# The carried state's part of a chunked attention as 64x64 tiles instead of full-array products

## The chip, the cores and the metric

One core of a Trainium2 chip runs the whole kernel. The metric is the device time of one execution in microseconds (us). The median of three timed runs is 383.86 us (382.5 to 383.86). TensorE is the matrix engine, VectorE, ScalarE and GpSimd are the elementwise engines, SyncE issues DMAs. A "bank" is one of eight banks of PSUM, the memory that TensorE writes.

## The reference, cut to what matters

Three stages follow each other: a gated recurrent attention, a token and channel MLP, and a gated MLP. Only the first is touched.

```python
for t in range(S):                      # S = 768, B = 2 batches, H = 8 heads, D = 40
    m_new = max(f_gate[t] + m, i_gate[t])
    f_stab, i_stab = exp(f_gate[t] + m - m_new), exp(i_gate[t] - m_new)
    C = f_stab * C + i_stab * outer(v[t], k[t])      # D x D for each batch and head
    n = f_stab * n + i_stab * k[t]
    y[t] = sigmoid(o_gate[t]) * (C @ q[t]) / max(abs(n . q[t]), 1)
```

## The kernel before, in words

The attention is computed in six chunks of 128 tokens. Inside a chunk the recurrence becomes a masked product of queries and keys; what came before the chunk is held in a state of 40 x 41 numbers for each of the 16 pairs of batch and head (41 because the normalizer n is carried as one more column). The contribution of that state to the chunk's 128 tokens is called INTER.

The heads of a chunk are worked on in four groups of four (group g holds pairs 4g to 4g+3). For each group TensorE makes the exponents (L1016, L1019) and the scores (L1022) in `exponents_scores`; ScalarE turns the exponents into Dx (L609); VectorE multiplies scores and Dx into Pr (`weighted`, L785); TensorE multiplies Pr with v in `sums` (L1036). EXPO, SCORE and Pr have two buffers, used in turn.

TensorE's order in a chunk c, written out by hand, is: sums(0); the update of the state ("gains", L1047 for batch 0 and L1048 for batch 1); exponents and scores of group 2; sums(1); exponents and scores of group 3; INTER (L1056); sums(2); exponents and scores of group 0 of chunk c+1; sums(3); exponents and scores of group 1 of chunk c+1. The last chunk has no next one.

VectorE's order in a chunk is: a quarter of the sigmoid (reciprocal, L827); Pr of group 1; the new state SD (`update`, L796); another quarter; Pr of group 2; two quarters; Pr of group 3; INTER times its decay into carry (L803); hs for batch 0 (L811); Pr of group 0 of the next chunk; hs for batch 1; the denominators (L818 to L823). After the last chunk VectorE itself finishes the output of the stage (L364 to L370); for the chunks before, GpSimd does, after rden.

q and k lie transposed in SBUF: batch 0 in partitions 0 to 39 and batch 1 in partitions 64 to 103 (BOFF = 64, KP = 104). The state buffer SD has room for both batches in its columns, and is zero where a row's batch and a column's batch differ. So one product over 104 rows gives both batches at once, 128 tokens by 2 x 64 columns for one head:

```python
    INTER = pq[:, :].rearrange("p (h b e) -> p h b e", h=H, b=B)      # L66, two banks
            pe.wait_ge(state_ready, c + 1)                            # L1054
            for h in range(H):
                ins = pe.matmul(INTER[:, h, :, :], qp[j][0:KP, h, :], SD[j][0:KP, h, :, :], ...)
            ins.then_inc(inter_ready, 1)
```

In f32 each such product appears in the trace as two weight loads and two MATMUL instructions, called passes here. `sums` and the gains are written in halves already: their outputs go to partitions 0 to 63 and 64 to 127 of a bank, each half from all 128 rows.

The first four chunks run in a loop of two iterations with two chunks each, the last two are written out.

Of the kernel before, what the change touches and what calls it, by code (L numbers as in the profile page):

```python
# [23 lines left out]
B, H, S, D = 2, 8, 768, 40  # L24
# [5 lines left out]
BOFF = 64  # L30
KP = BOFF + D
# [20 lines left out]
def build(nc, qT, kT, kn, vn, on, ig_d, fg_d, w_tok1, w_tok2, w_ch1, w_ch2, w_in, g_ln, w_sgT, b_sg, w_out, out):  # L52
    ctx = ExitStack()

    def sem(name):
        return ctx.enter_context(nc.semaphore(name))

    def enter(stack, name, shape, dt=F32):
        return stack.enter_context(nc.sbuf_tensor(name, shape, dt))
# [3 lines left out]
    pq = ctx.enter_context(nc.psum_tensor("banks67", [P, 1024], F32))  # L63

    EXPO, SCORE, HEAD = pb[0:2], pb[2:4], pb[4:6]
    INTER = pq[:, :].rearrange("p (h b e) -> p h b e", h=H, b=B)  # L66

    WIDE, TOKB = pb[0:3], pb[3:6]
    TURN = [pq[:, 0:512], pq[:, 512:1024]]
# [23 lines left out]
    qp = [enter(att, f"qp{j}", [P, H, L]) for j in range(2)]  # L93
# [6 lines left out]
    SD = [enter(att, f"SD{j}", [P, H, B, VW]) for j in range(2)]  # L100
# [95 lines left out]
    state_ready = sem("state_ready")  # L196
# [533 lines left out]
    def _(dve):  # L730
# [57 lines left out]
        def chunk(it, j, more):  # L788
# [11 lines left out]
            def carried_over():  # L800
                dve.wait_ge(inter_ready, c + 1)
                wi = W[:, 1, bass.ds(c * G, G)].rearrange("p (b h) -> p h b", b=B)
                dve.tensor_tensor(carry[:, :, :, :], INTER[:, :, :, 0:D + 1],  # L803
                                  wi.unsqueeze(3).broadcast_to([P, H, B, D + 1]), ALU.mult).then_inc(carried, 1)
# [185 lines left out]
    def _(pe):  # L990
# [9 lines left out]
        for a, src in enumerate((A, M)):  # L1000
            for c in range(NC):
                n = (a * NC + c) * G
                ins = pe.transpose(HEAD[0][:, n:n + G], src[:, c * L:(c + 1) * L], ident[0:G, 0:G])
# [8 lines left out]
        def exponents_scores(c, j, g):  # L1012


            E, sc = EXPO[g % 2], SCORE[g % 2]
            pe.matmul(E[:, :], identb[:, :], flat(causal[:, :, :]), start=True, stop=False)  # L1016
            for hh in range(4):
                cols = slice(hh * L, (hh + 1) * L)
                pe.matmul(E[:, cols], sel[:, 4 * g + hh, :], M3[:, bass.ds(c * L, L)], start=False, stop=(hh == 3))  # L1019
            for hh in range(4):  # L1020
                b, h = divmod(4 * g + hh, H)
                ins = pe.matmul(sc[:, hh * L:(hh + 1) * L], kpad[j][0:KP, b, h, :], qp[j][0:KP, h, :],  # L1022
                                start=True, stop=True)
            ins.then_inc(es_ready, 1)

        def chunk(it, j, more):

            c = it * 2 + j

            def sums(g):  # L1030
                pe.wait_ge(p_ready, it * 8 + (4 * j + g + 1))
                for hh in range(4):
                    b, h = divmod(4 * g + hh, H)
                    for half in range(2):
                        rows = slice(half * 64, half * 64 + 64)
                        ins = pe.matmul(HEAD[b][rows, h * VW:(h + 1) * VW], Pr[g % 2][:, hh, rows],  # L1036
                                        v1_h(j, 4 * g + hh, VW), start=True, stop=True)
                return ins

            pe.wait_ge(v1_ready, c + 1)  # L1040
            pe.wait_ge(heads_taken, c * 2 + 1)
            sums(0)
            pe.wait_ge(ks_ready, c + 1)
            pe.wait_ge(heads_taken, c * 2 + 2)
            for h in range(H):
                cols = slice(h * VW, h * VW + D + 1)
                pe.matmul(HEAD[1][0:BOFF, cols], ks[j][:, h * D:h * D + BOFF], v1_h(j, h, D + 1), start=True, stop=True)  # L1047
                ins = pe.matmul(HEAD[1][BOFF:KP, cols], ks[j][:, CH + h * D:CH + (h + 1) * D],  # L1048
                                v1_h(j, H + h, D + 1), start=True, stop=True)
            ins.then_inc(gain_ready, 1)  # L1050
            exponents_scores(c, j, 2)
            sums(1)
            exponents_scores(c, j, 3)
            pe.wait_ge(state_ready, c + 1)  # L1054
            for h in range(H):
                ins = pe.matmul(INTER[:, h, :, :], qp[j][0:KP, h, :], SD[j][0:KP, h, :, :], start=True, stop=True)  # L1056
            ins.then_inc(inter_ready, 1)
            pe.wait_ge(state_ready, c + 2)
            sums(2)
            if more:  # L1060
                pe.wait_ge(m3_ready, 2)
                pe.wait_ge(chunk_loaded[1 - j], it * 64 + 64 * (1 + j))
                exponents_scores(c + 1, 1 - j, 0)
            sums(3).then_inc(pv_ready, 1)
            if more:
                exponents_scores(c + 1, 1 - j, 1)
# [5 lines left out]
        with pe.Fori(0, NC // 2 - 1) as it:  # L1072
            for j in range(2):
                chunk(it, j, True)
        for j in range(2):
            chunk(NC // 2 - 1, j, j == 0)
# [35 lines left out]
        for n in range(B * NC):  # L1112
            b, st = divmod(n, NC)
# [159 lines left out]
```

## Time and profile before

| | us |
|---|---|
| timed runs, median (lowest, highest) | 383.86 (382.5, 383.86) |
| the profiled execution's own time | 380.69 |
| its span (first to last instruction) | 378.9 |
| TensorE busy | 351.4 (93%) |
| VectorE busy | 216.4 (57%) |
| mean granted TensorE clock | 0.991 |

The attention stage ends near 97 us of the span; the rest is the two MLPs. A "chain that ended last" is followed back from the last instruction, at each step to what released it. Timelines give, for a group of like instructions, the start, the time from the first start to the last end, the engine, the line, the operation, output and inputs, shapes and count; in square brackets stands the idle time before it and what ended that. For a MATMUL the first shape is rows by columns of the weights, the second rows by moving columns. Some MATMUL records are missing from a trace.

### The profile page before, as it was taken

What the parts mean: (1) busy time and instruction counts of PE and PEld (TensorE: products, weight loads), DVE (VectorE), ACT (ScalarE), POOL (GpSimd) and SP (SyncE); (2) the same over time, 40 slices, a digit from 0 to 9 for tenths busy, and PEclk for the clock granted to TensorE, in tenths of its full rate; (3) what the DMA queues carried; (4) which work ended last, traced back from release to release, by engine and by line L of the source; (5) the groups of instructions that cost most, each with busy time, mean ns of one, the idle gap of its engine ahead of it and who ended that gap; (6) DMA issues with size and microseconds to landing.
All of it is one profiled execution on the core that took longest, in us unless ns stands there. A gap on an engine that the chain in (4) does not pass through costs nothing.

```text
span 378.9 us, 7052 instructions
## 1 busy us (share of the span) xinstructions
PE 351.4 (93%) x2675; PEld 336.1 (89%) x2686; DVE 216.4 (57%) x384; ACT 144.7 (38%) x312; POOL 156.7 (41%) x170
## 2 busy tenths in 40 slices
PE   1669999999788999999999999998989999999997
PEld 1568889898687999999999999997879998899996
DVE  7978899889588331532252234215985336973342
ACT  2536556743314320330142123314991115971110
POOL 8905898885337300500230010550676222762330
PEclk9989999999899999999999999999999999999999
DMA  7683345403542300110020000040000100001002
GB/s 200 175 295 92 127 138 169 154 2 91 146 138 64 106 2 1 32 51 0 0 83 0 0 2 0 17 137 0 2 0 2 35 17 2 1 19 35 0 19 87
DMA packets 11544, 23.10 MB, mean 61 GB/s; under 512 B 1184, under 2 KB 7072, under 8 KB 11520
## 3 DMA queue, kind: packets, MB, share of 16 engines
q1 hardware_dynamic: 11520, 22.78, 19.7%
q8 instruction: 15, 0.25, 0.3%
q14 instruction: 9, 0.07, 0.1%
HBM read 20.81 MB, written 1.97 MB: 60 GB/s over the span
## 4 chain that ended last, share of the span: by engine, by line
PE 75%; DVE 14%; ACT 6%; issue 3%; DMA 1%; POOL 0%; DVEq 0%; SPq 0%; ACTq 0%
PE bank L994 28%; PE bank L1153 6%; PE bank L1152 6%; PE bank L1151 6%; PE bank L1022 4%; PE bank L1036 3%; PE bank L1203 3%; PE bank L1201 3%; PE bank L1202 3%; PE banks L1056 2%; PE banks L994 2%; PE banks L1108 2%; PE banks L1201 1%; ACT tmp L700 1%; PE banks L1203 1%
## 5 line engine op out<-in xcount | busy, mean ns | idle before, releaser
L994 PE MATMUL bank<-uh,ch1h 128*128 128x384 f32 x144 | 48.8, 339 | 1.7 <-DVE hidl L854 1.7
L994 PE MATMUL bank<-ul,ch1h 128*128 128x384 f32 x144 | 48.2, 335 | 0.0
L854 DVE SCALAR_TENSOR_TENSOR hidl<-bank,hidh 128x384 fp32r<-128x384 f32 x48 | 26.6, 557 | 37.4 <-ACT hidh L661 37.4
L661 ACT ACTIVATE hidh<-bank 128x384 fp32r<-128x384 f32 x48 | 23.6, 492 | 60.7 <-PE bank L994 60.7
L1151 PE MATMUL bank<-ch2h,hidh 128*128 128x320 f32 x144 | 45.0, 312 | 0.0
L1153 PE MATMUL bank<-ch2h,hidl 128*128 128x320 f32 x144 | 44.5, 309 | 0.0
L1152 PE MATMUL bank<-ch2l,hidh 128*128 128x320 f32 x144 | 44.4, 309 | 0.0
L609 ACT ACTIVATE Dx<-bank,AM 128x128 f32<-128x128 f32 x96 | 27.4, 366 | 31.4 <-PE bank L1022 31.3
L544 POOL COPY X<-x2c 128x960 f32<-128x960 f32 x4 | 3.9, 987 | 85.4 <-DVE x2c L907 85.4
L906 DVE TENSOR_TENSOR x2c<-bank,X 128x320 f32<-128x320 f32 x12 | 5.9, 492 | 52.0 <-PE bank L1153 52.0
L994 PE MATMUL bank<-uh,ch1l 128*128 128x384 f32 x96 | 32.1, 334 | 0.0
L994 PEld LDWEIGHTS bank<-uh,ch1h 128*128 128x128 f32 x144 | 27.0, 188 | 2.1 <-DVE hidl L854 2.0
L1022 PE MATMUL bank<-qp,kpad 104*128 104x128 f32 x192 | 28.5, 294 | 0.0
L571 POOL TENSOR_TENSOR gtl<-tmp,gth 128x384 fp32r<-128x384 f32 x14 | 14.5, 1039 | 30.5 <-ACT gth L726 30.5
L994 PEld LDWEIGHTS bank<-ul,ch1h 128*128 128x128 f32 x144 | 27.1, 188 | 0.0
L1152 PEld LDWEIGHTS bank<-ch2l,hidh 128*128 128x128 f32 x144 | 27.1, 188 | 0.0
L1151 PEld LDWEIGHTS bank<-ch2h,hidh 128*128 128x128 f32 x144 | 27.0, 188 | 0.0
L1153 PEld LDWEIGHTS bank<-ch2h,hidl 128*128 128x128 f32 x144 | 27.0, 188 | 0.0
L827 DVE RECIPROCAL X<-X (+1 forms) x24 | 26.7, 1133 | 0.5 <-issue 0.4
L1022 PEld LDWEIGHTS bank<-qp,kpad 104*128 104x128 f32 x192 | 25.0, 204 | 0.0
L726 ACT ACTIVATE gth<-tmp 128x384 fp32r<-128x384 f32 x14 | 7.3, 525 | 39.1 <-DVE tmp L957 39.1
L1036 PE MATMUL bank<-v,Pr 128*64 128x64 f32 x384 | 16.9, 232 | 4.5 <-DVE Pr L785 4.3
(213 smaller groups left out, 958.6 us busy)
## 6 DMA issues: line engine op xcount, KB each, us to landing
stage<-w_sgT_dram SPq DMA_DIRECT2D x3, 768.0 KB, 4.4
kr<-kn_dram SPq DMA_DIRECT2D x6, 320.0 KB, 4.6
vr<-vn_dram SPq DMA_DIRECT2D x6, 320.0 KB, 5.0
X<-on_dram SPq DMA_DIRECT2D x6, 320.0 KB, 5.5
kpad<-kT_dram SPq DMA_DIRECT2D x12, 160.0 KB
qp<-qT_dram SPq DMA_DIRECT2D x12, 160.0 KB
stage<-w_ch_dram SPq DMA_DIRECT2D x3, 640.0 KB, 4.1
out_dram<-yo SPq DMA_DIRECT2D x12, 160.0 KB, 1.8
```

The lines of the kernel that those rows point to most:

```text
L609: ins = act.activation(Dx[g % 2][:, hh, :], EXPO[g % 2][:, hh * L:(hh + 1) * L], ACT.Exp, bias=AM[:, 0, bass.ds(c * G + (4 * g + hh), 1)])
L661: act.activation(hidh[:, f, :], WIDE[wide_n(0, f) % 3][:, 0:CK], ACT.Relu).then_inc(hi_ready, 1)
L827: return dve.reciprocal(xb, xb)
L854: dve.scalar_tensor_tensor(out=dst, in0=bank, scalar=0.0, in1=f32(hi), op0=ALU.max, op1=ALU.subtract).then_inc(wide_taken, 1)
L994: ins = pe.matmul(bank, a, x, start=(n == 0), stop=(n == len(terms) - 1))
L1022: ins = pe.matmul(sc[:, hh * L:(hh + 1) * L], kpad[j][0:KP, b, h, :], qp[j][0:KP, h, :], start=True, stop=True)
L1036: ins = pe.matmul(HEAD[b][rows, h * VW:(h + 1) * VW], Pr[g % 2][:, hh, rows], v1_h(j, 4 * g + hh, VW), start=True, stop=True)
L1151: pe.matmul(bank, hidh[:, f, rows], ch2h[:, f, :], start=(f == 0), stop=False)
L1152: pe.matmul(bank, hidh[:, f, rows], ch2l[:, f, :], start=False, stop=False)
L1153: ins = pe.matmul(bank, hidl[:, f, rows], ch2h[:, f, :], start=False, stop=(f == NF - 1))
L1201: pe.matmul(bank, vnh[:, s, cols], sgh[:, s, tok], start=(s == 0), stop=False)
L1203: ins = pe.matmul(bank, vnl[:, s, cols], sgh[:, s, tok], start=False, stop=(s == NC - 1))
```

## The change

The view INTER gets the batch as its outermost index, so that batch 0 lies in one bank and batch 1 in the other. The wait for the state moves ahead of the exponents and scores of group 3. The eight products become 32: for each head, each half of the tokens and each batch one product over that batch's 40 rows, with 64 tokens as output partitions and 41 columns. Batch 0 uses rows 0 to 39 of the array (its lower row half), batch 1 rows 64 to 103 (its upper row half); the token halves use the two column halves. VectorE's carry (L803) keeps its text and reads through the new view.

```diff
-    INTER = pq[:, :].rearrange("p (h b e) -> p h b e", h=H, b=B)
+    INTER = pq[:, :].rearrange("p (b h e) -> p h b e", h=H, b=B)
...
             exponents_scores(c, j, 2)
             sums(1)
+            pe.wait_ge(state_ready, c + 1)
             exponents_scores(c, j, 3)
-            pe.wait_ge(state_ready, c + 1)
             for h in range(H):
-                ins = pe.matmul(INTER[:, h, :, :], qp[j][0:KP, h, :], SD[j][0:KP, h, :, :], start=True, stop=True)
+                for half in range(2):
+                    toks = slice(half * 64, half * 64 + 64)
+                    for b in range(B):
+                        rows = slice(b * BOFF, b * BOFF + D)
+                        ins = pe.matmul(INTER[toks, h, b, 0:D + 1], qp[j][rows, h, toks], SD[j][rows, h, b, 0:D + 1],
+                                        start=True, stop=True)
             ins.then_inc(inter_ready, 1)
             pe.wait_ge(state_ready, c + 2)
             sums(2)
```

## Rows read from the trace of the kernel before

**Rows 1.** The page's chain that ended last, by engine.

```profile
PE 75%; DVE 14%; ACT 6%; issue 3%; DMA 1%; POOL 0%; DVEq 0%; SPq 0%; ACTq 0%
```

**Rows 2.** Chain of waits in order of time, 0 to 130 us: start, us, what.

```profile
62.06 1.79 PE banks L1056 x16
...
87.08 0.76 DVE carry L803
...
88.27 0.50 DVE hs L811
```

**Rows 3.** Busy time by stretch: us, each engine, granted clock, DMA share, GB/s.

```profile
61.10:72.20 11.10, 10.78 (x164) 9.89 (x165) 10.03 (x17) 7.10 (x22) 9.41 (x8) 1.00 0.49 155
```

**Rows 4.** Timeline of VectorE, 27 to 98 us.

```profile
33.66 0.69 DVE L785 TENSOR_TENSOR Pr<-bank,Dx 128x512 f32<-128x512 f32 x1 [1.58 <-ACT Dx L609]
...
44.82 0.69 DVE L785 TENSOR_TENSOR Pr<-bank,Dx 128x512 f32<-128x512 f32 x1 [0.99 <-ACT Dx L609]
...
56.12 0.69 DVE L785 TENSOR_TENSOR Pr<-bank,Dx 128x512 f32<-128x512 f32 x1 [0.73 <-ACT Dx L609]
...
59.51 1.00 DVE L796 TENSOR_TENSOR SD<-bank,sdec 64x328 f32<-64x328 f32 x2
...
64.38 0.63 DVE L785 TENSOR_TENSOR Pr<-bank,Dx 128x512 f32<-128x512 f32 x1
...
67.16 0.69 DVE L785 TENSOR_TENSOR Pr<-bank,Dx 128x512 f32<-128x512 f32 x1 [0.88 <-ACT Dx L609]
...
78.28 0.69 DVE L785 TENSOR_TENSOR Pr<-bank,Dx 128x512 f32<-128x512 f32 x1 [0.97 <-ACT Dx L609]
```

**Rows 5.** Timeline of ScalarE, the exponentials of chunk 4's group 0.

```profile
65.99 1.14 ACT L609 ACTIVATE Dx<-bank,AM 128x128 f32<-128x128 f32 x4 [2.14 <-PE bank L1022]
```

**Rows 6.** Timeline of TensorE, the last chunk's sums(2) and sums(3).

```profile
86.02 0.69 PE L1036 MATMUL bank<-v,Pr 128*64 128x64 f32 x16
87.13 0.69 PE L1036 MATMUL bank<-v,Pr 128*64 128x64 f32 x16 [0.42 <-DVE Pr L785]
```

**Rows 7.** Timeline of TensorE around chunk 3's INTER.

```profile
60.95 1.11 PE L1022 MATMUL bank<-qp,kpad 104*128 104x128 f32 x8
61.90 1.95 PE L1056 MATMUL banks<-SD,qp 104*128 104x128 f32 x16
63.78 0.69 PE L1036 MATMUL bank<-v,Pr 128*64 128x64 f32 x16
...
64.84 1.11 PE L1022 MATMUL bank<-qp,kpad 104*128 104x128 f32 x8
65.88 0.69 PE L1036 MATMUL bank<-v,Pr 128*64 128x64 f32 x16
66.50 0.39 PE L1016 MATMUL bank<-causal,identb 128*128 128x512 bf16 x1
```

**Rows 8.** Timeline of TensorE, chunk 3's gains, in column halves.

```profile
57.38 0.20 PE L1047 MATMUL bank<-v,ks 128*64 128x41 f32 x1
57.39 0.20 PE L1048 MATMUL bank<-v,ks 128*40 128x41 f32 x1
57.42 0.23 PE L1047 MATMUL bank<-v,ks 128*64 128x41 f32 x1
57.42 0.24 PE L1048 MATMUL bank<-v,ks 128*40 128x41 f32 x2
57.47 0.23 PE L1047 MATMUL bank<-v,ks 128*64 128x41 f32 x1
...
58.17 0.29 PE L1047 MATMUL bank<-v,ks 128*64 128x41 f32 x2
```

**Rows 9.** Timeline of GpSimd, its wait for VectorE in chunk 4.

```profile
69.12 1.26 POOL L364 TENSOR_TENSOR hs<-hs,rden 128x640 f32<-128x640 f32 x1 [1.47 <-DVE rden L823]
```

**Rows 10.** Busy time by stretch, columns as in rows 3: the stage's end.

```profile
94.00:100.00 6.00, 3.43 (x21) 2.70 (x20) 5.07 (x9) 2.02 (x3) 0.00 (x0) 0.99 0.62 141
99.90:103.40 3.50, 3.50 (x16) 3.50 (x15) 0.49 (x1) 0.77 (x3) 2.88 (x1) 0.51 0.54 177
```

## The prediction

> **What bounds the kernel now.** I began with the page's chain that ended last: TensorE holds 75% of it [rows 1]. The edit touches only the attention stage, so I read the chain there piece by piece. In chunk 3 it stays on TensorE, and the edited group L1056 stands in it with 1.79 us [rows 2]. In the last chunk it runs over VectorE (carry, then hs) [rows 2].
>
> The stretch table shows how narrow TensorE's lead is: in 11.10 us of a steady chunk TensorE is busy 10.78 and VectorE 10.03 [rows 3]. I therefore looked for VectorE's idle time. It is one gap per chunk, ahead of the first product of the next chunk (L785), and it ends with ScalarE's Dx [rows 4]. ScalarE in turn had idled 2.14 us until TensorE's scores L1022 [rows 5]. So in each chunk the order is: L1056, sums(2), exponents and scores of the next chunk, ScalarE's exponentials, VectorE's product, sums(0). Time taken out of L1056 comes out of that path until the gap is used up. The gaps after chunks 0 to 4 are 1.58, 0.99, 0.73, 0.88 and 0.97 us [rows 4], together 5.15 us: more than that VectorE can't give. After chunk 5 no next chunk follows; its last sums (87.13) wait for VectorE anyway [rows 6]. So five chunks count, not six.
>
> **The change part by part.** *What it removes.* Eight f32 products of 104 rows, 128 columns and 128 moving columns, each run as two passes: 16 instructions. From the first of them at 61.90 to the next group at 63.78 they hold TensorE 1.88 us [rows 7].
>
> *What it adds.* 32 products of 40 rows by 64 columns by 41 moving columns, also in two passes: 64 instructions, 16 on each quarter of the array. The state's update L1047 has the same two numbers, 64 columns of weights and 41 moving, and it is issued in column halves with L1048. One half starts an L1047 pass every 58 ns (thirteen starts from 57.47 to 58.17, so twelve gaps in 0.70 us), although each pass is drawn 230 ns long; L1048 on the other half starts beside it, the first two 10 ns apart (57.38 and 57.39) [rows 8]. So a tile has its own stream at 58 ns a pass, and the halves run abreast. If four quarters run abreast in the same way, 16 rounds of 58 ns are 0.93 us. To that comes what a group pays to fill and empty: sums of 16 passes (8 rounds, 0.47 us) take from 65.88 to 66.50, 0.62 us, before a full-array group follows [rows 7], so 0.15 us. Together 1.08 us.
>
> *A switch of tile form.* Before, L1056 followed the scores L1022 in the same full-array form. L1022 took 0.95 us when it was followed so (60.95 to 61.90) and 1.04 us when a tiled group followed (64.84 to 65.88) [rows 7]. I charge 0.09 us; the switch out of L1056 into sums(2) was there before and is in the 0.15.
>
> Sum for one chunk: 1.88 − 1.08 − 0.09 = 0.71 us. That is below every gap of [rows 4], though only 0.02 us below that of chunk 2. Five chunks: 3.55 us.
>
> *Bounds of the unshown price.* No row has a pass that uses half of the array's rows. At the fast end a pass is paced by the 41 moving columns, as L1048 (40 weight columns) starts out, with 57.39 and twice from 57.42 on to L1047's third or fourth pass, some 36 ns a pass [rows 8]; 16 of them and the same 0.24 give 0.82 us, a saving of 1.06 us per chunk, and the gaps cap it: 1.06 + 0.99 + 0.73 + 0.88 + 0.97 = 4.63 us. At the slow end no two quarters overlap: 64 × 58 ns = 3.71 + 0.24 = 3.95 us, a loss of 2.07 us per chunk. I take 58 ns with four abreast, because L1047 has the same weights and moving sizes and its two halves do overlap.
>
> *The wait for the state (L1054) goes ahead of the scores of group 3.* Behind it on TensorE stand those scores, then everything. It waits for the update that VectorE made in the chunk before (L796 at 59.51, for the scores of chunk 4 that follow the sums some 12 us later) [rows 4]. It is true long before, so I cost it at nothing; a gain is excluded because nothing was waiting there.
>
> *The new order of INTER (batch outermost).* Batch 0 lies in one bank, batch 1 in the other; the carry L803 reads 41 elements in turn from the two. It takes 0.76 us of the chain now [rows 2]. Its element count is unchanged, so I take no change; if the bank changes cost it a third more (0.25 us), the gaps shrink by as much, the five chunks give 0.71 + 0.71 + 0.48 + 0.63 + 0.71 = 3.24 us, and the forecast rises by 0.3 us. It can't gain, since it already runs without a gap ahead of it. The other quarters of the old product (the zero blocks of SD) are simply not computed; SD's zeroing stays.
>
> *What is late next.* With 0.71 us less a chunk lasts about 10.4 us. VectorE's work of 10.0 fits. sums(3), at 65.88 now and 65.17 then, needs the product of 64.38, over by 65.01 [rows 4, 7]: it fits by 0.16 us. GpSimd idles 1.47 us a chunk before rden [rows 9], so it fits too. DMA holds 1% of the chain [rows 1]. After the attention stage everything is released by it and moves with it.
>
> **Sum.** The profiled execution took 380.69 us, 1.79 above its span of 378.9. 380.69 − 3.55 = 377.1. The timed runs have a median of 383.86, 3.17 above the profiled one; their 382.5 to 383.86 do not contain it, so I carry the difference over: 383.86 − 3.55 = 380.3 us, 0.9% faster.
>
> **Rivals.** *Row halves don't overlap (ends slower).* Column halves are shown abreast, row halves are not. If the two batches take turns, it is 32 rounds: 32 × 58 ns = 1.86 + 0.15 + 0.09 = 2.10 us, 0.22 more than the 1.88 of now. TensorE holds the chain, so five chunks lose 1.1 us: 385.0 us. It decides from 28 rounds on, where 28 × 58 ns + 0.24 reaches 1.88. For it: no row shows otherwise. Against it: L1047 and L1048 don't keep step at first (by 57.47 L1048 has three starts to two of L1047) [rows 8], so each tile has a stream of its own and a later pass is not held up by the pass before it on another tile.
>
> The Trainium skill ("TensorEngine Tiling (Array Packing)", section Key Properties) says that different tiles load weights and multiply in parallel, row tiles as well; no row here shows that for row tiles.
>
> *Issue of passes is the bound.* Count instead of shape: L1047 and L1048 together are 32 passes from 57.38 to some 58.25, 27 ns each [rows 8]. If that is a floor for any pass with its weight load, 64 × 27 ns = 1.73 + 0.24 = 1.97 us, a loss of 0.09 per chunk: 383.86 + 0.45 = 384.3 us. Against it: five passes start between 57.38 and the sixth at 57.47, 18 ns each [rows 8].
>
> The Trainium skill ("TensorE: Matmul & The Clock Gate", section Wait — 56ns, not 53.3ns?) states such a floor, about 25 ns from start to start however few columns move; by it 64 passes would be an estimated 1.6 us and the change would come out near 383.7. The starts at 57.38 and 57.39 are closer than that, so the trace speaks against it, for a short burst at least.
>
> *No overlap at all*: 2.07 us × 5 = 10.4 us, and in the last chunk sums(3) would end at 86.02 + 2.07 + 2 × 0.62 = 89.33 [rows 6], 1.1 after the hs at 88.27 that needs it [rows 2]: 383.86 + 11.5 = 395 us. Against it: the halves of rows 8.
>
> *Half of the saving is lost further on.* The clock is granted at 0.51, which is its 1.2 GHz level, from 99.9 to 103.4, after a stretch (94 to 100) in which TensorE was busy 3.43 of 6 us [rows 10]. That stretch costs up to 1.75 us against 2.4 GHz. An earlier end of the stage may move or lose such a stretch, so this belongs to the spread of each case, not to its middle.
>
> **How the numbers follow.** Four abreast 0.74 (380.3; its own range 378.6 to 382.1: the clock stretch of 1.75 us to either side, which takes in the cap of 4.63 us at 379.2). Row halves in turn 0.13 (385.0), the issue floor 0.08 (384.3), no overlap 0.05 (395). That the change does not do what it says would be one of the last three. The range 378.1 to 385.2 leaves out the last and the tails. Half a percent, 1.9 us, is about what a measurement of this kernel can tell from no change: faster than 381.9 has 0.70 (the first case less its upper tail), slower than 385.8 has 0.07, the rest 0.23.
>
> **What would show it.** Right: L1056 appears as 64 instructions per chunk, first start to the next group's first start about 1.1 us; L1022 before it 1.04 instead of 0.95; the distance of sums(2) from chunk to chunk 10.4 us instead of 11.1; VectorE's gap before the first product shrunk to 0.02 to 0.3 us (0.9 after chunk 0); carry still 0.76 in the chain. Wrong: L1056 at 1.7 to 2.1 us (then the starts tell which rival: pairs every 58 ns, or single starts every 25 to 27), or L1056 at 1.1 and the period still 11.1, which would mean that VectorE's gap was not free.

## The result and the profile after

| | before | after |
|---|---|---|
| timed runs, median (lowest, highest), four each | 383.18 us (381.0, 383.86) | 377.51 us (376.92, 379.84) |
| profiled execution, its span | 380.69, 378.9 us | 377.74, 375.9 us |

The ratio is 0.988 (95% interval 0.984 to 0.992): 1.2% faster, 5.7 us between the medians; 0.9% and 3.55 us were forecast. The same pair, timed twice more, gave 0.989 (0.983 to 0.995) and 0.991 (0.988 to 0.995). The medians need one remark: each kernel's executions fall into groups by the mean granted clock, up to 3 us apart, so a median of four depends on the mixture. At a mean clock of 0.99 or more the kernel before took 380.1 to 381.2 us (30 of the 60 executions timed later) and the changed one 376.9 to 378.0 (8 of all its 19); their middles, 380.8 and 377.3, differ by 3.5 us. The traces give the same size: from the first start of INTER in chunk 0 to that in chunk 5 it is 56.02 us before (28.12 to 84.14) and 52.57 after (28.73 to 81.30), 3.45 us less over the five chunks; two later profiles of the changed kernel have 52.57 and 52.64.

The page's chain by engine barely moves against [rows 1]:

```profile
PE 73%; DVE 15%; ACT 6%; issue 4%; DMA 1%; POOL 0%; DVEq 0%; SPq 0%; ACTq 0%
```

TensorE's timeline around chunk 3's INTER, the answer to [rows 7]:

```profile
59.45 1.11 PE L1022 MATMUL bank<-qp,kpad 104*128 104x128 f32 x8
60.49 1.14 PE L1060 MATMUL banks<-SD,qp 40*64 40x41 f32 x64
61.56 0.69 PE L1036 MATMUL bank<-v,Pr 128*64 128x64 f32 x16
...
63.67 0.69 PE L1036 MATMUL bank<-v,Pr 128*64 128x64 f32 x16
64.28 0.39 PE L1016 MATMUL bank<-causal,identb 128*128 128x512 bf16 x1
```

64 passes hold TensorE from 60.49 to 61.56, 1.07 us, and the scores ahead of them take 1.04 us (59.45 to 60.49): 2.11 us in all against 2.83 of before, 0.72 us less. How the quarters start is seen when the stretches are cut narrow (length, then busy time of TensorE and, in brackets, how many passes of L1060 are in flight in it; then the same for weight loads, the granted clock, the DMA share and GB/s):

```profile
60.49:60.52 0.03, 0.03 (x4) 0.03 (x4) 1.00 0.90 341
60.59:60.62 0.03, 0.03 (x8) 0.03 (x12) 1.00 1.14 427
60.65:60.68 0.03, 0.03 (x12) 0.03 (x12) 1.00 0.69 256
60.70:60.73 0.03, 0.03 (x16) 0.03 (x11) 1.00 1.43 555
```

Four passes begin within the first 0.03 us. The next four follow after 79 ns, and from there on four more come every 58 ns. VectorE's timeline, the answer to [rows 4], shows what became of its gaps, and the start of the stage's output (L364; it started at 89.57 before):

```profile
33.47 0.69 DVE L785 TENSOR_TENSOR Pr<-bank,Dx 128x512 f32<-128x512 f32 x1 [0.86 <-ACT Dx L609]
...
43.91 0.69 DVE L785 TENSOR_TENSOR Pr<-bank,Dx 128x512 f32<-128x512 f32 x1 [0.28 <-ACT Dx L609]
...
54.51 0.69 DVE L785 TENSOR_TENSOR Pr<-bank,Dx 128x512 f32<-128x512 f32 x1
...
64.95 0.69 DVE L785 TENSOR_TENSOR Pr<-bank,Dx 128x512 f32<-128x512 f32 x1 [0.27 <-ACT Dx L609]
...
75.36 0.69 DVE L785 TENSOR_TENSOR Pr<-bank,Dx 128x512 f32<-128x512 f32 x1 [0.26 <-ACT Dx L609]
...
86.64 3.83 DVE L364 TENSOR_TENSOR hs<-hs,rden 128x320 f32<-128x320 f32 x1
```

Against 33.66, 44.82, 56.12, 67.16 and 78.28 the lead grows from 0.19 to 0.91, 1.61, 2.21 and 2.92 us: 0.72, 0.70, 0.60 and 0.71 a chunk from the second on. At the stage's output it is 2.93, so the last chunk adds nothing. The busy time by stretch (columns as in rows 3) shows how close VectorE has come in one period of chunk 3:

```profile
59.40:70.00 10.60, 10.28 (x215) 9.35 (x215) 10.13 (x17) 7.35 (x23) 9.55 (x8) 1.00 0.57 161
```

Only chunk 0 gives 0.19 instead of 0.71. The stretch from 21.7 to 25.8, in the profile before and then after (the granted clock is the third number from the end):

```profile
21.70:25.80 4.10, 3.74 (x59) 3.72 (x61) 2.77 (x5) 0.00 (x0) 0.00 (x0) 0.62 1.04 381
```

```profile
21.70:25.80 4.10, 3.68 (x54) 3.66 (x56) 2.77 (x6) 0.00 (x0) 0.00 (x0) 0.50 1.04 397
```

TensorE had idled 3.89 us before it there and 4.92 us here, and was granted the lower level (0.50, 1.2 GHz) for all of the stretch here and for most of it there. sums(1) of chunk 0 starts at 26.63 instead of 26.11: 0.52 us, which is just what 0.19 lacks to 0.71. The edited products are not the cause, since the first of them starts later, at 28.73; and the profile of the first experiment below, which has the old INTER, is 0.60 us late at the same place (26.71). So the stretch goes with the execution. Why it is longer in some executions is not shown.

### The profile page after: what moved, and what is told of

Read it like the earlier page. It is cut to its first block, busy times and chain, and to the rows that moved or that the text cites. A ratio compares the mean times of both kernels' runs of the same rounds, so it can differ in the third digit from the quotient of the medians.

```text
span 375.9 us, 7628 instructions
## 1 busy us (share of the span) xinstructions
PE 345.0 (92%) x2963; PEld 329.5 (88%) x2974; DVE 217.8 (58%) x384; ACT 145.0 (39%) x312; POOL 157.0 (42%) x170
## 4 chain that ended last, share of the span: by engine, by line
PE 73%; DVE 15%; ACT 6%; issue 4%; DMA 1%; POOL 0%; DVEq 0%; SPq 0%; ACTq 0%
PE bank L994 28%; PE bank L1158 6%; PE bank L1157 6%; PE bank L1156 6%; PE bank L1022 4%; PE bank L1207 3%; PE bank L1208 3%; PE bank L1206 3%; PE bank L1036 2%; PE banks L994 2%; PE banks L1113 2%; PE banks L1206 2%; ACT tmp L700 1%; DVE Pr L785 1%; PE banks L1207 1%
```

## The experiments

Line numbers are each kernel's own. INTER's length is read from its first start to the start of sums(2).

**1. The wait alone.** The kernel before, with one line moved:

```diff
+            pe.wait_ge(state_ready, c + 1)
             exponents_scores(c, j, 3)
-            pe.wait_ge(state_ready, c + 1)
```

> The kernel before with only the wait for the state moved ahead of the scores of group 3; INTER stays eight full-array products. If the whole gain comes from the quarters (my theory), INTER stays at 1.88 us from its first start to the next group's, the period at 11.1 us, and the time is that of the kernel before within 0.5%. If the place of the wait brought part of it (TensorE could not run ahead past it), the distance from the scores of group 3 to sums(2), 2.83 us before, shrinks by 0.1 us or more and the time by 0.5 us or more.

Ratio 1.001 (0.997 to 1.005). TensorE's timeline, chunk 3:

```profile
61.55 1.11 PE L1022 MATMUL bank<-qp,kpad 104*128 104x128 f32 x8
62.50 1.95 PE L1056 MATMUL banks<-SD,qp 104*128 104x128 f32 x16
64.38 0.69 PE L1036 MATMUL bank<-v,Pr 128*64 128x64 f32 x16
```

2.83 us as before. The place of the wait is worth nothing with the old products. (The quarters with the wait in its old place were not tried.) This profile, at 384.19 us the slowest of its ten, also shows where most of its 3.5 us over the profile of the kernel before lie. A stretch of it, and the piece of its chain:

```profile
107.90:114.90 7.00, 6.01 (x23) 6.04 (x24) 3.97 (x11) 0.00 (x0) 0.39 (x1) 0.51 0.45 151
```

```profile
108.89 6.44 PE bank L994 x24
```

The clock is at its lower level (0.51) for 7 us behind the stage, after TensorE had waited for VectorE; the same 24 products took 3.75 us in the changed kernel's profile, 2.7 us less. INTER is the old one here, so such a stretch does not need the change.

**2. Row halves only.** The changed kernel without the token halves:

```diff
-                for half in range(2):
-                    toks = slice(half * 64, half * 64 + 64)
-                    for b in range(B):
-                        ins = pe.matmul(INTER[toks, h, b, 0:D + 1], qp[j][rows, h, toks], SD[j][rows, h, b, 0:D + 1], ...)
+                for b in range(B):
+                    ins = pe.matmul(INTER[:, h, b, 0:D + 1], qp[j][rows, h, :], SD[j][rows, h, b, 0:D + 1], ...)
```

> The changed kernel with row halves only: 16 products of 40 rows by 128 columns by 41 moving, batch-outermost layout kept. Theory A (a pass is paced by the larger of its weight columns and its moving columns, and tiles run abreast): 128 weight columns pace a pass at 112 ns as in the kernel before, two row halves abreast give 16 x 112 ns = 1.79 + 0.24 = 2.03 us with the switch, so INTER about 1.94 and the time that of the kernel before or up to 1 us over it. Theory B (the gain comes from the 41 moving columns instead of 128): 32 passes in two rows of 39 ns each, 0.62 + 0.24 = 0.86 us, and a time at least as low as the changed kernel's. If row halves don't overlap at all: 32 x 112 ns = 3.6 us and some 9 us more.

Ratio 1.000 (0.998 to 1.003). TensorE's timeline, chunk 3:

```profile
61.57 1.11 PE L1022 MATMUL bank<-qp,kpad 104*128 104x128 f32 x8
62.61 1.98 PE L1058 MATMUL banks<-SD,qp 40*128 40x41 f32 x32
64.53 0.69 PE L1036 MATMUL bank<-v,Pr 128*64 128x64 f32 x16
```

1.92 us for 32 passes. Had the row halves taken turns it would be 3.6, so they run abreast: in the trace the starts come in pairs 7 ns apart, and a pair follows every 112 ns, the first steps apart. But 41 moving columns instead of 128 bring nothing while the weights have 128 columns. Theory B falls. The ratio of 1.000 is again a mixture: at a clock of 0.99 or more this kernel took 381.3 to 381.8 us, some 0.8 us over the kernel before, and the trace gives 0.6 (0.03 in INTER and 0.09 in the scores, five times). Both batches' products go to different banks here as in the changed kernel; whether row halves would run abreast into one bank was not tried.

**3. Column halves only.** The kernel before, both batches in one product, without the padding columns:

```diff
-                ins = pe.matmul(INTER[:, h, :, :], qp[j][0:KP, h, :], SD[j][0:KP, h, :, :], start=True, stop=True)
+                for half in range(2):
+                    toks = slice(half * 64, half * 64 + 64)
+                    ins = pe.matmul(INTER[toks, h, :, 0:D + 1], qp[j][0:KP, h, toks], SD[j][0:KP, h, :, 0:D + 1], ...)
```

> The kernel before with column halves only: 16 products of 104 rows by 64 columns by 82 moving (both batches, without the padding columns), wait and layout as before. Theory A: 82 moving columns pace a pass, between 58 ns (64) and 112 ns (128), so 73 ns; 16 rounds of two halves give 1.17 + 0.15 = 1.32 us, 0.09 for the switch, so 0.47 us less per chunk and 2.3 us less in all. Theory B (quarters have nothing to do with it, fewer moving columns do): about the same. If column halves of this shape don't overlap: 32 x 73 ns = 2.3 us, some 3 us more.

377.81 us beside 380.92, ratio 0.992 (0.988 to 0.995). TensorE's timeline, chunk 3:

```profile
59.42 1.11 PE L1022 MATMUL bank<-qp,kpad 104*128 104x128 f32 x8
60.46 1.35 PE L1058 MATMUL banks<-SD,qp 104*64 104x82 f32 x32
61.64 0.63 PE L1036 MATMUL bank<-v,Pr 128*64 128x64 f32 x16
```

1.18 us: the 16 rounds are there, at 71 ns in the trace after a first step of 0.12 us, but not the 0.15 us that I added for filling and emptying; sums(2) behind it has the same column halves, which fits. With the scores' 1.04 it saves 0.61 us a chunk, 3.05 us in five, where 2.3 were forecast in all; between the medians it is 3.1. So most of the change's 0.72 us comes from cutting tokens into column halves and dropping the padding; the row halves add 0.1 us on top.

**4. INTER twice.** The changed kernel with the head loop run over twice:

```diff
-            for h in range(H):
+            for h in range(2 * H):
+                h = h % H
```

> The changed kernel with the 32 products of INTER issued twice (same inputs, same outputs). Each quarter then has 32 passes: if 58 ns a pass and four abreast hold, INTER takes 1.08 + 0.93 = 2.01 us, and with 0.09 for the switch a chunk is 0.22 us longer than in the kernel before: 1.1 us over it, about 5 us over the changed kernel. If TensorE's time in INTER is not what the period hangs on (VectorE or ScalarE is), the time stays at the changed kernel's.

382.79 us beside 380.92, ratio 1.003 (1.000 to 1.006). TensorE's timeline, chunks 1 and 3:

```profile
40.49 1.14 PE L1061 MATMUL banks<-SD,qp 40*64 40x41 f32 x63
42.12 1.15 PE L1061 MATMUL banks<-SD,qp 40*64 40x41 f32 x65 [0.50 <-issue]
43.20 0.69 PE L1036 MATMUL bank<-v,Pr 128*64 128x64 f32 x16
...
64.10 2.08 PE L1061 MATMUL banks<-SD,qp 40*64 40x41 f32 x128
66.11 0.69 PE L1036 MATMUL bank<-v,Pr 128*64 128x64 f32 x16
```

2.01 us in chunk 3, the forecast to a hundredth, and 1.9 us more than the kernel before where 1.1 was expected. The rest is in chunk 1: a stop in mid-group, after 63 passes, that waited for nothing the profile names makes its INTER 2.71 us (40.49 to 43.20), 0.70 more. The other chunks have none. TensorE's time in INTER goes into the period, up as well as down.

**5. Half of INTER.** The changed kernel with four heads' INTER left out (their part of the banks is set to zero once, before the first chunk; that line is not shown):

```diff
-            for h in range(H):
+            for h in range(H // 2):
```

> The changed kernel with INTER for four of the eight heads only; the other four heads' INTER is left out (their banks are zeroed once at the start), so TensorE's work in INTER falls by 8 of 16 rounds, 0.46 us a chunk. Theory (VectorE's gaps cap what TensorE can give): the gaps left in the changed kernel are 0.86, 0.28, 0.00, 0.27 and 0.26 us, so the five chunks give 0.46 + 0.28 + 0 + 0.27 + 0.26 = 1.3 us, the gaps of chunks 1 to 4 go to zero, and the time is 1.3 us (0.3%) below the changed kernel. Rival (TensorE still bounds the stage): 5 x 0.46 = 2.3 us below it, gaps still open.

377.68 us beside 378.65 of the changed kernel, four executions each; the difference of 1.0 us is too uncertain to tell 1.3 from 2.3, and the traces settle it. VectorE's timeline, the product ahead of chunk 5:

```profile
73.86 0.68 DVE L785 TENSOR_TENSOR Pr<-bank,Dx 128x512 f32<-128x512 f32 x1
```

No gap is left, here or after chunks 1 to 3. 73.86 against 75.36 are 1.50 us, of which 0.22 were there already at chunk 0's third product (27.80 against 28.02): 1.28 us for the five chunks, where 1.3 were forecast by the cap and 2.3 without it. INTER itself fell to 0.61 us (59.61 to 60.22):

```profile
59.61 0.68 PE L1062 MATMUL banks<-SD,qp 40*64 40x41 f32 x32
60.22 0.69 PE L1038 MATMUL bank<-v,Pr 128*64 128x64 f32 x16
```

**6 and 7. VectorE out of the way.** The changed kernel with the sigmoid on ScalarE, and then the same with half of INTER left out. The core of the edit (L598, L821, and `chunk` of VectorE):

```diff
-            act.activation(xc, xc, ACT.Exp, scale=-1.0).then_inc(eo_ready, 1)
+            act.activation(xc, xc, ACT.Tanh, scale=0.5).then_inc(eo_ready, 1)
...
-                dve.tensor_scalar(d3, d3, 1.0, None, ALU.max).then_inc(bounded, 1)
+                dve.tensor_scalar(d3, d3, 1.0, 2.0, ALU.max, ALU.mult).then_inc(bounded, 1)
...
-            sigmoid(0, 0)
             weighted(it, j, 1)
             update()
-            sigmoid(0, 1)
             weighted(it, j, 2)
-            sigmoid(1, 0)
-            sigmoid(1, 1).then_inc(sig_ready, 1)
             weighted(it, j, 3)
```

> The changed kernel with the sigmoid of the output gate made on ScalarE, as tanh of half the gate plus 1 (the factor 2 goes into the denominator), so VectorE's four reciprocals of 1.13 us a chunk are gone (4.5 us a chunk, some 27 us in all) and ScalarE has the same two operations on that tensor as before. If VectorE bounds only what is left of its gaps, the chunks gain little, about 0.1 us each where VectorE was late, as TensorE's 10.4 us a chunk then bounds; the last chunk, which runs over VectorE, gains 1 to 3 us: 374.5 to 376.5 us in all. If VectorE already bounds the changed kernel throughout, the period falls well under 10.4 us and the gain is over 4 us. If tanh and exp make ScalarE reload its function each time, Dx comes late and the time rises.

> The two edits together: tanh in place of VectorE's reciprocals, and INTER for four of eight heads only (four heads' INTER left out). With VectorE out of the way TensorE bounds, so the 0.46 us that half of INTER is worth should come through in all of the first five chunks: 2.3 us below the tanh kernel (e6), against 1.3 us between the changed kernel and its half (e5). If the cap on e5 was something else than VectorE, the difference stays at 1.3 us or less.

The tanh kernel took 377.26 us, 378.65 for the changed one beside it; with half of INTER 374.04. The median of the tanh kernel lies above the 374.5 to 376.5 us expected; only its one execution at a clock of 0.99 or more, 375.36, lies inside. With four executions at different clocks the 3.2 us between the two medians say little, so I go by the traces. Busy time by stretch in the tanh kernel, one period:

```profile
59.10:69.50 10.40, 10.08 (x213) 9.14 (x213) 5.94 (x12) 7.13 (x23) 9.43 (x8) 1.00 0.56 162
```

and VectorE's product ahead of chunk 5 and the stage's output, in the tanh kernel, then that product in the one with half of INTER:

```profile
75.01 0.69 DVE L785 TENSOR_TENSOR Pr<-bank,Dx 128x512 f32<-128x512 f32 x1 [1.20 <-ACT Dx L609]
...
85.43 3.82 DVE L364 TENSOR_TENSOR hs<-hs,rden 128x320 f32<-128x320 f32 x1
```

```profile
72.42 0.69 DVE L785 TENSOR_TENSOR Pr<-bank,Dx 128x512 f32<-128x512 f32 x1 [0.74 <-ACT Dx L609]
```

With 4 us a chunk taken off VectorE the five chunks gain only 0.3 us (75.01 against 75.36), so VectorE was in the way by no more than that; 0.9 us more come in the last chunk (85.43 against 86.64). With VectorE free, the same half of INTER is worth 75.01 − 72.42 = 2.59 us, less 0.25 at the outset: 2.34, the full 5 x 0.46. So the cap in experiment 5 was VectorE.

**8, 10 and 11. The changed kernel again, and the tanh kernel again.**

> The changed kernel again, beside the others on the same chip. Expected at 377.4 us against 380.9 of the kernel before: 3.5 us, ratio 0.991, which is the forecast's 3.55 us; the first comparison's 5.7 us between medians then came from the slower cluster of the kernel before (383 to 384), which has a longer stretch at the lower clock. If the change really is worth 5 us or more, the ratio comes out at 0.987 or lower again.

> The tanh kernel again, beside the changed kernel. From the first run's traces the stage's end (the start of VectorE's output, L364) came 1.2 us earlier than in the changed kernel (85.43 against 86.64), so 1.2 us less at the same clock, ratio to the changed kernel 0.997; more than 2 us or slower would say that the clock stretches behind the stage differ systematically.

> The changed kernel as the reference of this call: 377.0 to 378.0 us in executions with the clock at 0.990 or above, 379 to 380 in those at 0.986 and below, and 3.0 to 3.6 us below the kernel before at the same clock.

The changed kernel: 378.65 us beside 383.02, ratio 0.989 (0.983 to 0.995), and 379.86 beside 382.96, 0.991 (0.988 to 0.995). The last time its three executions at 0.99 or above took 377.0 to 377.3, eight of the kernel before 380.3 to 381.2, 3.7 us apart, just over the 3.0 to 3.6 expected; at 0.982 the two lie at 380.3 and 383.8, 3.5 us apart. So of the 5.7 us some 3.5 are the change and the rest is mixture. The tanh kernel: 377.43 us, 0.986 (0.982 to 0.990) of the kernel before, so below the changed kernel both times, by 1.4 and 2.4 us. The second exceeds the 1.2 us expected, and the 2 us that were named as a sign of a systematic difference in the clock behind the stage. The profiles show none: from L364 to the last instruction the tanh kernel takes 290.7 and 290.8 us, the changed one 289.2, 290.6 and 290.5. The intervals overlap, and only the 1.2 us at the stage's end are shown by a trace.

**9. Eighths.** The tanh kernel with column quarters:

```diff
-                for half in range(2):
-                    toks = slice(half * 64, half * 64 + 64)
+                for quarter in range(4):
+                    toks = slice(quarter * 32, quarter * 32 + 32)
```

> The tanh kernel (VectorE out of the way) with INTER in eighths: column quarters of 32 tokens instead of halves, 64 products, 128 passes, 16 on each of eight tiles. If a pass is paced by the larger of weight columns (32) and moving columns (41), it takes 39 ns as L1048 did at the beginning, and eight abreast give 16 x 39 ns = 0.63 us. In the changed kernel the starts of neighbouring tiles are about 7 ns apart; if that is what TensorE needs to begin any pass, 128 x 6.7 ns = 0.86 us bound. With 0.15: INTER 0.78 or 1.01 instead of 1.08 us, five chunks 1.5 or 0.35 us below the tanh kernel. If passes can't be fed at that rate (instruction supply), it comes out above 1.08 us and slower.

380.02 us, 2.6 us above the tanh kernel. TensorE's timeline, chunk 3, and passes in flight in stretches of it:

```profile
61.87 1.34 PE L1051 MATMUL banks<-SD,qp 40*32 40x41 f32 x128
63.13 0.69 PE L1027 MATMUL bank<-v,Pr 128*64 128x64 f32 x16
```

```profile
61.86:62.08 0.22, 0.21 (x32) 0.22 (x33) 1.00 1.08 413
62.08:62.30 0.22, 0.22 (x49) 0.22 (x25) 1.00 0.74 274
```

1.26 us instead of 1.07. The first 32 passes start within 0.22 us, 6 to 7 ns each. After them the starts thin out: in the trace the other 96 spread over 0.88 us, 9 ns each, mostly two every 17 ns. Both expected values (0.78 and 1.01 us) were missed; the third case came in. In chunk 1 INTER takes 1.59 us: after 63 passes, the same count as in experiment 4, it stops for 0.31 us, and behind the stop another 32 passes start at 6 ns each. That passes are not supplied fast enough fits a quick 32 at the start and after a stop, and a slow rest, but what holds them back was not isolated. Five times 0.19 us and the stop make 1.3 us of the 2.6; the rest is not accounted for.

## Why the prediction was right, step by step

- **The size of INTER.** 1.08 us was summed from 16 rounds of 58 ns and 0.15; 1.07 was measured. The 0.09 for the switch of form is there too (1.04 instead of 0.95 for the scores). Doubled and halved, INTER measured 2.01 and 0.61, steps of 0.94 and 0.46, so 0.93 and 0.15 are each right.
- **Four abreast.** The step without a row of its own, and the one that carried the forecast. Row halves run abreast (experiment 2), column halves do (3), and all four do (rows after). The rival of row halves in turn and that of no overlap are out.
- **The issue floor.** As worked out at 27 ns a pass it is out: 64 passes take 16.7 ns each. The figure of some 25 ns from start to start in the Trainium skill ("TensorE: Matmul & The Clock Gate", section Wait — 56ns, not 53.3ns?) does not hold across tiles here: four starts lie within 0.03 us. The eighths suggest a limit on supply lower down, near 9 ns a pass.
- **One to one on the path, until VectorE's gap is used up.** Chunks 1, 2 and 4 give 0.70 to 0.72. Chunk 3 gives 0.60. VectorE has no gap left ahead of it, at 54.51, where I had left 0.02 us; and just before, chunk 2's sums(3) at 53.26 waited for the product that began at 52.58, which I had put 0.16 us clear from chunk 3's rows. The chain after shows it:

```profile
52.58 0.64 DVE Pr L785
...
53.26 0.69 PE bank L1036 x16
```

- **Five chunks, not six**, and nothing from the wait or the new order of INTER: the lead is 2.92 us at the first product of chunk 5 and 2.93 at the stage's output, experiment 1 shows that the wait is worth nothing, and the carry is 0.76 us in the chain as before.
- **The sum.** 3.55 us forecast, 3.45 in the traces and 3.5 to 3.7 at equal clock. In the one profiled pair it is 2.95: 0.52 lost to the longer clock stretch in chunk 0 and 0.11 after chunk 2. The period is 10.6 us in the first chunks and 10.4 in the last (sums(2) at 40.41, 51.02, 61.56, 71.97).
- **The level.** Here the forecast was off. The median, 377.51 us, lies below 380.3 and even below its range from 378.1, because the base was wrong: 383.86 was a median of three executions of 382.5 to 383.86, all of them as long as those that had a clock of 0.987 or less later, while three of the four of the changed kernel ran at 0.99 or more. What the first medians show beyond 3.5 us is this mixture. I had put a clock stretch at up to 1.75 us to either side. The stretch that I named, 99.9 to 103.4, is not in the profile after, and this brought 0.1 us there: from L364 to the last instruction it is 289.3 us before and 289.2 after. With a stretch at 105 us, in two later profiles of the changed kernel, it is 290.6 and 290.5, and in experiment 1, with 7 us of it, 292.2. So such stretches went with anything from next to nothing to 3 us.
- **What the prediction didn't see.** It gave the quarters the whole credit. Column halves with 82 moving columns alone bring 0.61 of the 0.72 us, and need no other layout.

## What to carry to other kernels

In the f32 products here, the price of a pass followed the larger of its weight columns and its moving columns; cut the larger one into tiles and don't expect anything from cutting the smaller. When an edit takes time from the engine that holds the chain, read the next engine's gap in every period first: here it was 0.7 to 1.0 us from the second period on, the edit used 0.71, and the next 0.46 us of the same kind were worth only half.

## What the runs showed of the hardware that was not expected

- An f32 pass with 128 weight columns takes 112 ns even with 41 moving columns (experiment 2: 16 rounds in 1.92 us with fill and empty), and with 64 weight columns 71 ns at 82 (experiment 3) and 58 ns at 41 (the changed kernel).
- A change of tile form between groups went with about 0.1 us on each side: the scores take 1.04 instead of 0.95 us ahead of a tiled group, and experiment 3, with column halves on both sides of the second border, is 0.1 us shorter there than its rounds and 0.15 would give.
- 64 passes kept up at 14.5 ns each. 128 at the same pace stopped once, in chunk 1, the second chunk of the loop (0.70 us more, experiment 4). 128 smaller ones fell behind after the first 32, and stopped in chunk 1 as well (experiment 9).
